# The low parts of x of the second and third tile move from VectorE to GpSimd

## The diff under test

The `x_low` of tiles 1 and 2 is written in GpSimd's list, between the two `push_down` of slots 9 and 13, and leaves VectorE's list. It counts on a semaphore of its own, `po_xl`, and those who waited for VectorE's count wait for the new one. The weighted sums of tiles 2 and 3 now wait for `xu` alone; the next `scale` waits for the GpSimd subtraction that reads `xu`.

```diff
+        def low_done(engine, t):
+            if t < OLD:
+                engine.wait_ge(po_xl, t)
+            else:
+                engine.wait_ge(ve_xT, t - OLD + 1)
...
+                elif pr == 0 and 1 < t <= OLD:
+                    pe.wait_ge(ve_xu, t - 1)
                 elif pr == 0 and t:
-                    pe.wait_ge(ve_xT, t - 1)
+                    low_done(pe, t - 1)
...
-                if m is not None and m % PR == 0:
-                    pe.wait_ge(ve_xT, m // PR)
+                if m is not None and m % PR == 0 and m:
+                    low_done(pe, m // PR)
...
                 if t < OLD:
-                    act.wait_ge(ve_xT, min(t + 1, OLD - 1))
+                    act.wait_ge(po_xl, min(t + 1, OLD - 1))
...
                 if t >= 2:
+                    dve.wait_ge(po_xl, t - 1)
                     dve.wait_ge(pe_z, t - 1)
                 nc.vector.tensor_tensor(xu[:], ps_x[:, :], inv_b[:], ALU.mult).then_inc(ve_xu, 1)
...
-            SCALE, LOW, DIRECT_LOW = {1: 3, 2: 7}, {1: 5, 2: 8}, 9
+            SCALE, DIRECT_LOW = {1: 3, 2: 7}, 9
...
-                if t is not None and done == LOW.get(t, DIRECT_LOW):
+                if t is not None and t >= OLD and done == DIRECT_LOW:
                     x_low(t)
...
+            def x_low(t):
+                pool.wait_ge(ac_xT, t)
+                if t >= 2:
+                    pool.wait_ge(pe_b, PR * (t - 1))
+                nc.gpsimd.tensor_tensor(xT_lo[:, t % 2, :, :], xu[:].rearrange("p (c t) -> p c t", c=DK),
+                                        xT_hi[:, t % 2, :, :].bitcast(F32), ALU.subtract).then_inc(po_xl, 1)
...
                     push_down(j, 0)
+                    if spread_tile(n) is not None:
+                        x_low(spread_tile(n))
                     if n == PR + 1:
                         x_first_low(PR - 1)
                     push_down(j, 1)
```

More of the change, by code:

```diff
@@ L236, in build @@
         ac_xT, ac_a, ac_b, ac_h = (sem(n) for n in ("ac_xT", "ac_a", "ac_b", "ac_h"))
-        po_xT, ac_x0, ac_d, ac_n = (sem(n) for n in ("po_xT", "ac_x0", "ac_d", "ac_n"))
+        po_xT, po_xl, ac_x0, ac_d, ac_n = (sem(n) for n in ("po_xT", "po_xl", "ac_x0", "ac_d", "ac_n"))
         ac_w, ac_wo, ac_y, ac_z = (sem(n) for n in ("ac_w", "ac_wo", "ac_y", "ac_z"))
@@ L777, in down @@
                     if k == 0 and j == 0:
-                        pe.wait_ge(ve_xT, NT - 1)
+                        low_done(pe, NT - 1)
                         pe.wait_ge(ac_a, NP)
@@ L1288, in x_low @@
                     dve.wait_ge(pe_b, PR * (t - 1))
-                whole = xu[:] if t < OLD else ps_x[:, :]
-                nc.vector.tensor_tensor(xT_lo[:, t % 2, :, :], whole.rearrange("p (c t) -> p c t", c=DK),
+                nc.vector.tensor_tensor(xT_lo[:, t % 2, :, :], ps_x[:, :].rearrange("p (c t) -> p c t", c=DK),
                                         xT_hi[:, t % 2, :, :].bitcast(F32), ALU.subtract).then_inc(ve_xT, 1)
             FIRST_SUMS, SUMS, LATE_SUMS = 12, 11, 11
-            SCALE, LOW, DIRECT_LOW = {1: 3, 2: 7}, {1: 5, 2: 8}, 9
+            SCALE, DIRECT_LOW = {1: 3, 2: 7}, 9
             def between(n, done):
```

## The program it belongs to

```python
B, H, S, D = 2, 8, 576, 64                      # q, k, v
scores = scale * np.matmul(q, k.transpose(0, 1, 3, 2))
kth = np.partition(scores, -32, axis=-1)[..., -32:-31]
attn = softmax(np.where(scores >= kth, scores, -1e9))
x = (attn @ v).transpose(0, 2, 1, 3).reshape(B * S, H * D)      # 1152 x 512
x = ((x @ w_a) * (x @ w_b)) @ w_out                             # 512 -> 1536 -> 512
p = probs / (probs.sum(-1, keepdims=True) + 1e-9)
for e in range(4):
    out += p[:, e:e + 1] * (np.maximum(x @ w1[e], 0) @ w2[e])   # 512 -> 1024 -> 512
```

## Baseline

| | before |
|---|---|
| median of 3 runs | 797.16 us |
| profiled execution, span | 795.2 us |
| TensorE busy | 776.9 us, 98% |
| VectorE busy | 566.2 us, 71% |
| ScalarE busy | 442.7 us, 56% |
| GpSimd busy | 396.4 us, 50% |
| chain that ended last | TensorE 89%, VectorE 7%, GpSimd 1%, ScalarE 1% |
| chain from 93.03 to 107.53 us (slots 9 and 10) | GpSimd rows of lines 1527, 1491, 1492, 1520, 1531 and 1496, then TensorE, then GpSimd again |
| chain from 107.53 to 180 us | TensorE rows alone |
| the two moved operations on VectorE | 1.05 us at 97.50, 0.69 us at 140.05 |

### One profiled run, no edit

One profiled execution on the slowest core, in us unless ns is written; L12 is line 12 of the kernel. 1 busy time (PEld: TensorE's weight loads), 2 busy tenths in 40 slices (PEclk: granted clock), 3 DMA queues, 4 the chain that ended last, 5 costly groups with the idle time before them and its releaser, 6 DMA issues.

```text
span 795.2 us, 14373 instructions
## 1 busy us (share of the span) xinstructions
PE 776.9 (98%) x5206; PEld 688.4 (87%) x5206; DVE 566.2 (71%) x1153; ACT 442.7 (56%) x878; POOL 396.4 (50%) x351
## 2 busy tenths in 40 slices
PE   6789999999999999999999999999999999999998
PEld 6677788888888888889998889899989998989997
DVE  7999999999999999996438744554347443473424
ACT  5788877878787887778555413432234322342210
POOL 6788965666666666667343212652046501563100
PEclk9999999999999999999999999999999999999999
DMA  9432586444544754445775003200212001310101
GB/s 334 130 120 88 210 300 225 173 173 161 171 164 153 253 178 162 158 157 195 242 247 164 1 27 107 62 19 1 75 59 80 1 27 54 88 45 1 54 1 67
DMA packets 53910, 97.94 MB, mean 123 GB/s; under 512 B 5713, under 2 KB 29265, under 8 KB 53841
## 3 DMA queue, kind: packets, MB, share of 16 engines
q1 hardware_dynamic: 53696, 96.96, 36.2%
q10 hardware_dynamic: 144, 0.07, 0.0%
HBM read 86.00 MB, written 11.01 MB: 122 GB/s over the span
## 4 chain that ended last, share of the span: by engine, by line
PE 89%; DVE 7%; POOL 1%; ACT 1%; issue 1%; ACTq 0%; POOLq 0%; DVEq 0%
PE ps L796 24%; PE ps L729 21%; PE ps L629 18%; PE ps L614 10%; PE ps L574 5%; PE ps L525 4%; PE ps L543 4%; DVE m L1244 2%; DVE work L1250 2%; PE ps L583 1%; DVE work L1238 1%; POOL p_sb L1496 1%; DVE m L1231 1%; PE ps L635 0%; PE ps L649 0%
## 5 line engine op out<-in xcount | busy, mean ns | idle before, releaser
L1244 DVE MAX8 m<-work 128x8 f32<-128x576 f32 x216 | 152.9, 747 | 0.0
L729 PE MATMUL ps<-x_hi,w_hi 128*128 128x256 f32 (+1 forms) x448 | 132.8, 296 | 0.4 <-DVE u_sb L1366 0.4
L1496 POOL TENSOR_TENSOR p_sb<-s_sb,p_sb 128x576 f32<-128x576 f32 x72 | 101.4, 1429 | 56.4 <-ACT p_sb L860 56.4
L1594 POOL TENSOR_TENSOR u_sb<-u_sb,p_sb 128x256 f32<-128x256 f32 (+1 forms) x32 | 31.6, 987 | 161.0 <-DVE u_sb L1379 161.0
L796 PE MATMUL ps<-w_hi,h_lo 128*128 128x512 f32 x286 | 111.8, 391 | 0.0
L796 PE MATMUL ps<-w_lo,h_hi 128*128 128x512 f32 x286 | 111.6, 390 | 0.0
L796 PE MATMUL ps<-w_hi,h_hi 128*128 128x512 f32 x286 | 111.6, 390 | 0.0
L1250 DVE MATCH_REPLACE8 work<-m,work 128x576 f32<-128x576 f32 x144 | 106.3, 743 | 0.0
L1386 DVE TENSOR_TENSOR c_sb<-ps,p_sb 128x256 f32<-128x256 f32 (+1 forms) x32 | 14.7, 458 | 117.7 <-PE ps L729 117.7
L729 PEld LDWEIGHTS ps<-x_hi,w_hi 128*128 128x128 f32 x448 | 84.4, 188 | 2.1 <-DVE u_sb L1366 0.6
L1019 ACT ACTIVATE h_hi<-c_sb 128x256 fp32r<-128x256 f32 (+1 forms) x32 | 14.2, 444 | 119.3 <-DVE c_sb L1386 119.3
(11 more groups left out here) (153 smaller groups left out, 2056.6 us busy)
## 6 DMA issues: line engine op xcount, KB each, us to landing
wo<-wo_d SPq DMA_DIRECT2D x96, 512.0 KB, 5.0
w_raw<-moe_w_in SPq DMA_DIRECT2D x32, 256.0 KB, 3.2
w_raw<-moe_w_in SPq DMA_DIRECT2D x16, 512.0 KB, 4.8
wo_d<-wo SPq DMA_DIRECT2D x12, 512.0 KB, 3.8
w_raw<-moe_w_a_in SPq DMA_DIRECT2D x4, 768.0 KB, 5.6
w_raw<-moe_w_b_in SPq DMA_DIRECT2D x4, 768.0 KB, 5.3
wo_raw<-moe_w_out_in SPq DMA_DIRECT2D x12, 256.0 KB, 6.6
x_d<-x_out_sb SPq DMA_DIRECT2D x9, 256.0 KB, 2.3
```

Source lines behind the costliest of these rows:

```text
L729: mm = nc.tensor.matmul(ps[:, bank, 0:NH[g]], w, x, start=first and c == n == 0, stop=last and c == HK - 1 and n == 2, skip_group_check=True)
L1244: nc.vector.max(m8[:, par, i, 8 * r:8 * r + 8], work[:, i, :]).then_inc(ve_top, 1)
L1496: nc.gpsimd.tensor_tensor(p_sb[:, head, :], s_sb[:, (2 * n + head) % 4, :], p_sb[:, head, :], ALU.subtract).then_inc(po_p, 1)
```

## Forecast, written ahead of the run

The prediction took TensorE to bound the kernel in these slots, with hardly any slack towards GpSimd. It summed 797.2 + 1.0 (slot 9) + 2.5 (slot 13) = 800.7 us, between 799.0 and 802.0, slower.

## On the chip

Slower: a run takes 0.62% more time than it did.

The changed kernel takes 802.25 us (median of 5 runs, 801.60 to 802.97) against 797.12 us (796.82 to 797.79) for the kernel before on the same chip: a ratio of 1.0062, 95% interval 1.0050 to 1.0075, or 5.1 us slower. The execution that was profiled is the fastest of the five (801.60 us, span 799.4 us); its span is 4.2 us longer than that of the profile before.

What follows compares the result with a forecast made beforehand.

Steps and rivals of the forecast that it cites:

- Slot 9, about 1.0 us: Slot 9: GpSimd's second mask ends later, then exponential, score copies and TensorE's transposes follow, 0.8 to 1.3 us, say 1.0.
- Slot 13, a wait of about 2.5 us: Slot 13: GpSimd stands still until `xT_hi` at 140.02, its product ends at 143.7 not 139.55, TensorE waits about 2.5 us.
- The step that failed: Whole kernel: 797.2 us plus 1.0 for slot 9 and 2.5 for slot 13 makes 800.7 us.
- Nothing is given back: Behind slots 9 and 13: the chain is TensorE's own rows without gaps, so the 1.0 and 2.5 us stay lost.
- The way to the other side: After slot 13: TensorE makes good its waits as VectorE hands over earlier, about 797.8 us; within 0.2% had 9%.

## Afterwards

### Why the prediction was right in its mechanism and short in its sum

Here a tile is 128 tokens, the second and third tile are tiles 1 and 2, and a slot is the turn of one unit of 2 heads through the engines. `xT_hi` is x rounded by ScalarE, which the moved subtraction needs as its input. The cause of the 5.1 us, stated outright: the subtraction of the third tile was put into GpSimd's list, in slot 13, in front of a mask and a product that were ready to run, while its own input, `xT_hi`, was still 2.9 us away. TensorE waited 2.43 us for that product, and then ran 3.3 us of matmuls at a granted clock of 0.51 instead of 1.00. With this subtraction alone moved the kernel loses 4.0 us (801.11 against 797.14 us). The subtraction of the second tile, in slot 9, costs about 1 us more.

| part | foreseen | measured | how |
|---|---|---|---|
| second tile, slot 9 | 1.0 us | 1.0 us | its subtraction alone moved: 798.38 against 797.41 us |
| third tile, slot 13, the wait | 2.5 us | 2.6 us | its subtraction alone moved, TensorE kept busy with zeros through the wait: 799.72 against 797.14 us |
| third tile, slot 13, the lower clock | none | 1.4 us | the same without the zeros: 801.11 against 799.72 us |
| sum | 3.5 us | 4.9 us | both moved: 802.25 against 797.12 us, 5.1 us |

- **Slot 9, about 1.0 us: right.** The prediction said that the 1.3 us subtraction between the two masks would delay the second exponential, the score copies and TensorE's transposes. The subtraction took 1.29 us, the transposes came 0.8 us later, and with the second tile's subtraction alone moved the kernel lost 1.0 us (interval 0 to 1.5 us). That the 1.0 us agree to a tenth is luck: in the trace of the changed kernel the 0.8 us at the transposes are 0.67 us by the next slot, where TensorE no longer waits for GpSimd's product.
- **Slot 13, a wait of about 2.5 us: right.** The prediction had GpSimd stand still until `xT_hi` is written and TensorE wait for the product. The rows show GpSimd still for 2.89 us and TensorE waiting 2.43 us. That it is the place and not the engine is shown by two runs: with the third tile's subtraction still on GpSimd but behind the product, the kernel took 798.24 us, no more than with the second tile's alone (798.38 us); and with nothing moved, only a wait for `xT_hi` added between the masks, the kernel before took 799.16 us against 797.41.
- **The step that failed: the sum took the wait to be the whole price.** The prediction added 1.0 us for slot 9 and 2.5 us for the wait to 797.2 us, and nothing else. It left TensorE's rows behind the wait at the lengths that they had before. After 2.43 us without work TensorE was granted 1.2 GHz instead of 2.4 GHz, and the same 12 `up` matmuls took 3.32 us instead of 2.10, the 3 transposes ahead of them 0.90 instead of 0.33. With the third tile's subtraction alone moved, filling the wait with matmuls of zeros left the transposes where they were, kept the clock at 1.00 and gave 1.4 us back (799.72 against 801.11 us). So a term of about 1.4 us was missing: added to the predicted 800.7 us it makes 802.1 us, above the top of the range, 802.0 us; 802.25 us was measured.
- **"Nothing is given back": right but for a few tenths.** The prediction held that behind both slots the chain is TensorE's own rows without gaps. They have one small gap: in slot 14 of the kernel before, TensorE waited for GpSimd's normalisation, and 8 transposes took 1.11 us in the chain; in the changed kernel they take 0.87 us. The first `up` matmuls of slot 14 begin 4.56 us later (151.92 and 156.48 us), and the whole span is 4.2 us longer. VectorE's saved 1.74 us bought next to nothing: in slot 13 it stood 2.51 us waiting for the sums.
- **The way to the other side**, that TensorE would make good its wait in later slots because VectorE has less work, came about only in that gap of about 0.2 us, and it is not shown that VectorE's saved work is the reason: the gap is also gone (0.87 us) in the kernel before with only a wait added, where VectorE keeps its work. TensorE is busy 10.00 of the 10 us from 160 to 170 us in both kernels, so there is little else to take it from.

About 0.2 us between the parts and the whole are within the intervals. Where in the busy stretch the clock falls differed: at the first transposes in the changed kernel, 0.9 us into the stretch with the third tile alone moved. What decides that was not tried, nor whether an `xu` made earlier in VectorE's list would shorten the wait.

### What to carry to other kernels

Before an operation is moved onto an idle engine, look at what stands behind it in that engine's list and at when its input is ready: 1.3 us of work on an engine that was busy half of the span cost 4 us in front of a ready product, and behind it nothing that the runs could tell (798.24 us with both subtractions on GpSimd, 798.38 us with the second tile's alone). It gained nothing there either: the kernel before took 797.41 us. When a move makes TensorE wait on a path where it sets the end, read the granted clock of the stretch behind the wait as well as the wait: here the wait cost 2.6 us and the matmuls behind it about 1.4 us more. Of two runs that differ by a filler, check in the trace that the filler ended before the thing waited for.

### What the runs showed of the hardware

- After 2.4 us without work TensorE's granted clock fell in slot 13: 0.51 over 3.3 us of busy matmuls in the changed kernel, 0.50 over 3.2 us with the third tile's subtraction alone moved. After 1.70 us without work in the same slot it stayed at 1.00, and also with the 2.4 us filled by matmuls of zeros. During the wait itself the rows still show 1.00.
- A mask of 128x576 on GpSimd took 1.93 us in the kernel before with only a wait added, when VectorE subtracted two SBUF operands beside it, and 1.40 us in the changed kernel, where VectorE did not. The Trainium skill, "GPSIMD Engine Reference", section "Specifications", says that GpSimd's SBUF interfaces are shared with VectorE, with contention from VectorE instructions that have two SBUF inputs; these two rows agree.
- The 128x512 subtraction of slot 13 took 0.69 us on VectorE and 1.30 us on GpSimd. On VectorE in slot 9, beside GpSimd's masks, it took 1.05 us.
- A float32 matmul of 128x128 by 128 columns appears as two rows of about 0.11 us each in the chain (36 rows in 4.02 us for 18 matmuls), while each of the 8 `p_transpose` operations of the same size, which are transposes against the identity, appears as one row of about 0.11 us (8 in 0.87 us).
